# Attention on pairs of batches, with keys and values loaded linearly on 128 partitions and pooled values turned through DRAM

### What does this kernel compute?

```python
B, H, S, D = 8, 8, 576, 64            # batches, heads, queries, head size
k_p = k.reshape(B, H, 72, 8, D).mean(axis=3)       # eight keys become one
v_p = v.reshape(B, H, 72, 8, D).mean(axis=3)
scores = np.matmul(q, k_p.transpose(0, 1, 3, 2)) / np.sqrt(D)
attn = exp(scores - max); attn /= attn.sum + 1e-9
x = np.matmul(attn, v_p)              # then (4608, 512)
x = moe(x, noisy top-2 gate)          # 4608 tokens, 8 experts, hidden 1024
x = moe(x, top-1 gate)
```

### Which lines change?

Attention works on two batches at once. Keys of two batches (and then values) are read as one linear block over 128 partitions (16 heads times 8 parts of 72 rows), in three parts of 6 KB to a partition, into a ring of nine. Each partition then holds nine pooled positions. GpSimd does all the sums of the later pairs, VectorE those of the first pair. Keys are transposed nine positions to a pair, on 128 partitions. Pooled values are written to DRAM and read back with the 72 positions on partitions; the sync queue waits for the write in between. A tile now holds 64 queries of each of the two batches, and nine tiles make a pair. The scalar queue loads half of the first queries and the gates; the noise comes in one DMA later.

```diff
...
+J = S // HP
+JM = J - 1
+G = B // 2
+GRP = J
+CUT = 3
+RINGS = 9
...
+    pooled_v = nc.dram_tensor("pooled_v", (B, H, SP, D), F32, kind="Internal").ap()
...
-        kraw = put("kraw", [SP, 2, H, POOL * D])
-        vraw = put("vraw", [SP, 2, H, POOL * D])
+        ring = put("ring", [P, RINGS, CUT, POOL * D])
...
-        qb = put("qb", [P, 2, H, RQ * D])
-        qtail = put("qtail", [P, H, D])
-        ksum = put("ksum", [SP, H, 4 * D])
-        kp = put("kp", [SP, H, 2 * D])
-        kd = put("kd", [P, 2, H, SP])
-        vsum = put("vsum", [SP, H, 4 * D])
-        vp = put("vp", [SP, 2, H, OW])
-        vps = put("vps", [SP, DM])
+        qb = put("qb", [P, 2, H, JM * D])
+        qtail = put("qtail", [P, 2, H, D])
+        sums = put("sums", [P, GRP, 4 * D])
+        kp = put("kp", [P, GRP, 2 * D])
+        vpool = put("vpool", [P, GRP, D])
+        kd = put("kd", [P, 2, P, GRP])
+        vp = put("vp", [SP, 4, H, OW])
...
-            def keys_in(b):
-                if b == 2:
-                    sp.wait_ge(k0_sum1, 1)
-                elif b > 2:
-                    sp.wait_ge(ksum1, b - 2)
-                sp.dma_start(kraw[:, b % 2], k[b].rearrange("h (s r) d -> s h (r d)", r=POOL)).then_inc(k_loaded[b % 2], 16)
...
-                    sp.wait_ge(vsum1, b - 2)
-                sp.dma_start(vraw[:, b % 2], v[b].rearrange("h (s r) d -> s h (r d)", r=POOL)).then_inc(v_loaded[b % 2], 16)
...
-            def queries_in(b):
-                if b > 1:
-                    sp.wait_ge(qt_done, first(b - 2) + RQ + b % 2 + PRIMED)
-                sp.dma_start(qb[:, b % 2], q[b, :, 0:RQ * P].rearrange("h (p r) d -> p h (r d)", r=RQ)
-                             ).then_inc(q_loaded[b % 2], 16)
...
-
-            keys_in(0)
...
-            for m, g, o in ((0, w_gate, 0), (0, w_noise, E), (1, w_gate2, 0), (1, w_out2, E)):
...
-            keys_in(1)
+            def parts_in(g, of):
+                src = (k, v)[of][2 * g:2 * g + 2].rearrange("a h (s n) d -> (a h s) (n d)", n=GRP * POOL)
+                for t in range(CUT):
+                    n = 2 * CUT * g + CUT * of + t
+                    old = n - RINGS
+                    if old >= 2 * CUT:
+                        sp.wait_ge(sum1, old - 2 * CUT + 1)
+                    elif old >= CUT:
+                        sp.wait_ge(v0_sum1, old - CUT + 1)
+                    elif old >= 0:
+                        sp.wait_ge(k0_sum1, old + 1)
+                    size = CUT * POOL * D
+                    sp.dma_start(ring[:, n % RINGS].rearrange("p n d -> p (n d)"), src[:, t * size:(t + 1) * size]
+                                 ).then_inc(ring_loaded[n % RINGS], 16)
+
+            def tails_in(g):
+                for a, (top, end) in enumerate(sides):
+                    sp.dma_start(qtail[top:end, g % 2],
+                                 q[2 * g + a].rearrange("h (p j) d -> p h j d", j=J)[:, :, JM, :]
+                                 ).then_inc(tail_loaded[g % 2], 16)
+
+            def values_round(g):
+
+                if g:
+                    sp.wait_ge(vpool_ready, g)
+                else:
+                    sp.wait_ge(v0_ready, 1)
+                sp.dma_start(pooled_v[2 * g:2 * g + 2].rearrange("a h (s n) d -> (a h s) (n d)", n=GRP),
+                             vpool[:].rearrange("p n d -> p (n d)")).then_inc(v_written, 16)
+                sp.wait_ge(v_written, 16 * (g + 1))
+                if g >= 2:
+                    sp.wait_ge(pv_done, J * (g - 1) + PRIMED)
+                for e in range(2):
+                    b = 2 * g + e
+                    sp.dma_start(vp[:, b % 4, :, 0:D], pooled_v[b].rearrange("h s d -> s h d")).then_inc(v_back[b % 4], 16)
+
+            parts_in(0, 0)
+            parts_in(0, 1)
+            queries_in(sp, 0, JM // 2, JM, q0_loaded[1])
             tails_in(0)
-            values_in(1)
-            queries_in(1)
-            nz_of = nz[:].rearrange("p (g j) e -> p g j e", j=PR)
-            noise_of = noise.rearrange("(g a s) e -> g a s e", a=2, s=S)
-            for a in range(2):
-                j = a * (RQ + 1)
-                for g in range(B // 2):
-                    sp.dma_start(nz_of[:, g, j:j + RQ, :], noise_of[g, a, 0:RQ * P, :]
-                                 .rearrange("(p r) e -> p r e", r=RQ)).then_inc(noise_loaded, 16)
-                sp.dma_start(nz_of[a * HP:(a + 1) * HP, :, RQ, :], noise_of[:, a, RQ * P:S, :]
-                             .rearrange("g p e -> p g e")).then_inc(noise_loaded, 16)
-            for b in range(2, B):
-                keys_in(b)
-                if b % 2 == 0:
-                    tails_in(b // 2)
-                queries_in(b)
-                values_in(b)
+            values_round(0)
+            for g in range(1, G):
+                parts_in(g, 0)
+                if g >= 2:
+                    sp.wait_ge(qt_done, J * (g - 1) + PRIMED)
+                queries_in(sp, g, 0, JM, q_loaded[g % 2])
+                tails_in(g)
+                if g == 1:
+                    sp.dma_start(nz[:].rearrange("p (g j) e -> p g (j e)", j=J),
+                                 noise.rearrange("(g p j) e -> p g (j e)", g=G, j=J)).then_inc(noise_loaded, 16)
+                parts_in(g, 1)
+                values_round(g)
 
             def expert(g, e, w1, w2):
...
-            for b in range(1, B):
-                pool.wait_ge(k_loaded[b % 2], 16 * (b // 2 + 1))
-                pool.wait_ge(kp_done, 2 * b)
-                pool.tensor_tensor(ksum[:], kraw[:, b % 2, :, 0:4 * D], kraw[:, b % 2, :, 4 * D:8 * D], ALU.add).then_inc(ksum1, 1)
-                pool.wait_ge(v_loaded[b % 2], 16 * (b // 2 + 1))
-                if b == 1:
-                    pool.wait_ge(v0_ready, 2)
+            def halve(out_, a, n, done):
+                pool.tensor_tensor(out_, a[:, :, 0:n], a[:, :, n:2 * n], ALU.add).then_inc(done, 1)
+
+            def pool_pair(g, of):
+                for t in range(CUT):
+                    n = 2 * CUT * g + CUT * of + t
+                    pool.wait_ge(ring_loaded[n % RINGS], 16 * (n // RINGS + 1))
+                    halve(sums[:, t * CUT:(t + 1) * CUT], ring[:, n % RINGS], 4 * D, sum1)
+                pool.wait_ge(sum1, 2 * CUT * (g - 1) + CUT * of + CUT)
+                halve(sums[:, :, 0:2 * D], sums, 2 * D, sum2)
+                pool.wait_ge(sum2, 2 * (g - 1) + of + 1)
+                if of == 0:
+                    pool.wait_ge(kt_done, CUT * g + PRIMED)
+                    for c in range(2):
+                        halve(kp[:, :, c * D:(c + 1) * D], sums, D, kp_ready)
+                    pool.wait_ge(kp_ready, 2 * g)
                 else:
-                    pool.wait_ge(vp_ready, 2 * (b - 1))
-                pool.tensor_tensor(vsum[:], vraw[:, b % 2, :, 0:4 * D], vraw[:, b % 2, :, 4 * D:8 * D], ALU.add).then_inc(vsum1, 1)
-                pool.wait_ge(vsum1, b)
-                pool.tensor_tensor(vsum[:, :, 0:2 * D], vsum[:, :, 0:2 * D], vsum[:, :, 2 * D:4 * D],
-                                   ALU.add).then_inc(vsum2, 1)
-                pool.wait_ge(vsum2, b)
-                if b > 1:
-                    pool.wait_ge(pv_done, final(b - 2) + 1 + PRIMED)
-                pool.tensor_tensor(vp[:, b % 2, :, 0:D], vsum[:, :, 0:D], vsum[:, :, D:2 * D],
-                                   ALU.add).then_inc(vp_ready, 1)
-                pool.wait_ge(vt_done, b + PRIMED)
-                pool.tensor_tensor(vps[:].rearrange("p (h d) -> p h d", d=D), vsum[:, :, 0:D], vsum[:, :, D:2 * D],
-                                   ALU.add).then_inc(vp_ready, 1)
+                    pool.wait_ge(v_written, 16 * g)
+                    halve(vpool[:], sums, D, vpool_ready)
+                    pool.wait_ge(vpool_ready, g)
+
+            pool.wait_ge(v0_ready, 1)
+            for g in range(1, G):
+                pool_pair(g, 0)
+                pool_pair(g, 1)
...
+                    act.wait_ge(s_done, J * (g - 1) + PRIMED)
+                act.copy(kd[:, g % 2, :, t * CUT:(t + 1) * CUT].rearrange("p x n -> p n x"),
+                         bank[:, 0:CUT * P].rearrange("p (n x) -> p n x", x=P)).then_inc(kT_ready, 1)
 
             def values_out(b):
                 act.wait_ge(vt_done, b + 1 + PRIMED)
+                act.wait_ge(vw_done, b + PRIMED)
...
-            keys_out(0, 0)
-            keys_out(0, 1)
+            for t, bank in enumerate((psX[:, 0], psO[:, 0], psO[:, 1])):
+                keys_out(0, t, bank)
...
-                for b in range(B):
-                    if b and i in (first(b) - 5, first(b) - 4):
-                        keys_out(b, i - first(b) + 5)
-                    if i == (first(b) - 3):
+                if i == -1:
+                    for b in range(2):
                         values_out(b)
-                    if i == (first(b) - 2):
                         gated_out(b)
+                if later and step in (3, 4, 5):
+                    keys_out(g + 1, step - 3, psX[:, 0])
```

(219 more changed lines are left out.)

72 lines of the change are left out of this document (24 added, 48 removed).

### What did one profiled run look like?

One profiled execution on the slowest core, in us unless ns is written; L12 is line 12 of the kernel. 1 busy time (PEld: TensorE's weight loads), 2 busy tenths in 40 slices (PEclk: granted clock), 3 DMA queues, 4 the chain that ended last, 5 costly groups with the idle time before them and its releaser, 6 DMA issues.

```text
span 1915.9 us, 40742 instructions
## 1 busy us (share of the span) xinstructions
PE 1829.9 (96%) x11510; PEld 1494.0 (78%) x11564; DVE 569.8 (30%) x1214; ACT 501.4 (26%) x924; POOL 892.5 (47%) x847
## 2 busy tenths in 40 slices
PE   7998779999999999999999999998899999999997
PEld 4776558888888888888888888866788888788886
DVE  4677772222222222222222222203322222222221
ACT  3554342222222222222222222223222222122221
POOL 3667347263452633626337263151277537716210
PEclk9998989999999999999999999999699999999999
DMA  8886804243342422424325242154034323413100
GB/s 172 221 224 183 302 24 119 45 99 76 70 106 37 104 63 60 109 40 98 77 40 131 37 105 63 22 161 142 18 113 125 104 75 111 134 40 104 41 28 7
DMA packets 100664, 183.49 MB, mean 96 GB/s; under 512 B 19260, under 2 KB 27452, under 8 KB 100608
## 3 DMA queue, kind: packets, MB, share of 16 engines
q1 hardware_dynamic: 67808, 105.09, 19.3%
q0 software_dynamic: 24672, 58.75, 14.8%
q10 hardware_dynamic: 8128, 18.88, 2.9%
HBM read 137.05 MB, written 51.12 MB: 98 GB/s over the span
## 4 chain that ended last, share of the span: by engine, by line
PE 89%; DVE 4%; issue 2%; DMA 2%; POOL 1%; SPq 1%; ACT 0%; POOLq 0%; DVEq 0%; ACTq 0%
PE psQ L1199 12%; PE psQ L1201 12%; PE psS L1201 12%; PE psS L1200 12%; PE psS L1199 12%; PE psQ L1200 12%; PE psT L1228 5%; PE psX L1190 3%; PE psO L1141 2%; PE psT L1092 1%; PE psO L1268 1%; DMA vraw<-in_v_dram 1%; PE psS L1105 1%; PE psT L1051 1%; PE psS L1169 1%
## 5 line engine op out<-in xcount | busy, mean ns | idle before, releaser
L1199 PE MATMUL psS<-W,xh 128*128 x976 | 392.2, 402 | 6.1 <-DVE xl L932 4.5
L1199 PE MATMUL psQ<-W,hh 128*128 x976 | 393.6, 403 | 4.5 <-DVE hl L951 3.7
L1201 PE MATMUL psS<-W,xl 128*128 x976 | 384.5, 394 | 0.0
L1200 PE MATMUL psS<-W,xh 128*128 x976 | 383.8, 393 | 0.0
L1201 PE MATMUL psQ<-W,hl 128*128 x976 | 382.9, 392 | 0.0
L1200 PE MATMUL psQ<-W,hh 128*128 x976 | 381.0, 390 | 0.0
L531 POOL DMA_INDIRECT x<-y,scol x79 | 126.0, 1595 | 513.9 <-issue 260.9
L951 DVE TENSOR_TENSOR hl<-psT,hh 128x512 fp32r<-128x512 f32 x244 | 157.2, 686 | 629.7 <-ACT hh L701 629.7
L473 POOL TENSOR_TENSOR W<-raw,W 128x512 f32 x256 | 326.2, 1284 | 0.0
L687 ACT ACTIVATE y<-psQ,w_all 128x512 f32<-128x512 f32 x122 | 83.8, 687 | 618.2 <-PE psQ L1201 618.2
L1199 PEld LDWEIGHTS psS<-W,xh 128*128 128x128 f32 x976 | 184.9, 189 | 43.4 <-issue 7.6
(11 more groups left out here) (182 smaller groups left out, 1813.5 us busy)
## 6 DMA issues: line engine op xcount, KB each, us to landing
raw<-in_moe_w_dram SPq DMA_DIRECT2D x256, 256.0 KB, 2.7
kraw<-in_k_dram SPq DMA_DIRECT2D x8, 1152.0 KB
vraw<-in_v_dram SPq DMA_DIRECT2D x8, 1152.0 KB
x<-zeros SPq DMA_DIRECT2D x36, 256.0 KB, 2.8
x2t<-x ACTq DMA_DIRECT2D x36, 256.0 KB, 4.0
qb<-in_q_dram SPq DMA_DIRECT2D x8, 1024.0 KB, 11.6
x<-xa ACTq DMA_DIRECT2D x16, 512.0 KB, 7.0
xg<-x,gcol POOLq DMA_INDIRECT x122, 4.0
```

The lines of the kernel that those rows point to most:

```text
L1199: pe.matmul(o, a, hi, start=(c == 0), stop=False)
L1200: pe.matmul(o, a, lo, start=False, stop=False)
L1201: last = pe.matmul(o, b_, hi, start=False, stop=(c == count - 1))
```

### How long did it take before?

| | |
|---|---|
| median, three runs | 1913.93 us (1912.17 to 1927.12) |
| profiled execution: own time / span | 1917.98 us / 1915.9 us |
| busy: PE, DVE, ACT, POOL | 1829.9, 569.8, 501.4, 892.5 us |
| DMA, 20 to 60 us: share busy, rate | 0.90 to 0.91, 190 GB/s |
| DMA, 60 to 150 us | 0.83 to 0.85, 220 to 224 GB/s |
| DMA, 150 to 200 us | 0.62, 181 GB/s |
| granted clock of PE, 20 to 60 us and 150 to 250 us | 0.83 of full |
| the same, 60 to 150 us | 1.00 |
| POOL first sum of keys, 72x2048, between 60 and 220 us | 5 times 4532 ns |
| DVE rest of keys, between 60 and 220 us | 8.0 + 14.6 us |

### What was expected?

PE was taken to set attention's pace at 4.63 us a turn where nothing is late, with the experts unchanged. From 1914 us, 17 us of waits and 5 us at the start were subtracted, giving 1892 us, range 1878 to 1912.

### Did it help?

The kernel needs nearly the same time, 0.39% less.

| | before | after |
|---|---|---|
| median of 20 runs | 1923.53 us (1912.17 to 1940.24) | 1914.86 us (1912.06 to 1919.57) |
| profiled execution: own time / span | 1917.98 / 1915.9 us | 1918.84 / 1917.1 us |
| busy PE, DVE, ACT, POOL | 1829.9, 569.8, 501.4, 892.5 us | 1835.8, 546.3, 498.0, 855.5 us |
| first value product of attention ends | 39.4 us | 48.4 us |
| last one ends | 222.3 us | 224.2 us |

The kernel after is faster by 0.4%: ratio 0.9961, interval 0.9943 to 0.998. The three runs of before that were known ahead had a median of 1913.93 us, near the low end of its twenty. The runs of after lie much closer together, 7.5 us against 28 us. The two profiled executions happen to be within 1 us of each other, so a difference of the traces tells where time goes in each, and not what the medians differ by.

The account below looks back on a forecast made before the run.

Parts of the forecast that it names:

- 17 us of waits: In attention, three long turns priced against 4.63 us gave 20.7 us of waiting; 17 us of it was counted as gain.
- 5 us at the start: First tile's value product expected at about 35 us in place of about 40 us, through less pooling time and faster loads.
- the base: The time of the kernel before from which the forecast gains were subtracted, 1914 us.
- Slow loads and sums on 72 rows: Said to stand behind attention's waits: loads of 220 GB/s at 85% busy and POOL sums of 4.5 us each.
- The forecast pace of 4.63 us: Attention's turn where nothing is late, set by PE; should stay, with 32 score and 32 value products unchanged.
- The way to the other side: Late DRAM round costs 10 us at start, 8 us at each of three later pairs: 1926 us; slower by over 1%: 0.08.

### Why was the prediction wrong?

1892 us was forecast, in a range of 1878 to 1912 us, and 1914.86 us was measured; faster by over 1% had the largest chance, and it was 0.4%.

**Main cause of the outcome.** The change takes the second and third halving of the later keys off VectorE and gives them to GpSimd, and that is worth 17.2 us: with this part alone in the kernel before, the time was 1906.3 us against 1923.53 us. It then loses about 8 us at the start: with only the sums of the first values moved ahead of the first scores the kernel after took 1907.57 us, with only the first queries loaded before the values and the gates copied later 1906.33 us, against 1914.86 us. Linear loads, the work on pairs and the way through DRAM show no net gain beside it: these two repaired versions are level with the one part alone.

Set against the sum of the forecast (1914 less 17 us of waits less 5 us at the start), the step that failed by most is the start: 5 us of gain forecast, about 8 us of loss measured, some 13 of the 23 us missed. Nearly 10 more are the base, which was 1923.53 us and not 1914. The 17 us of waits agree with the 17.2 us only by luck, since they were counted from a misread chain and put down to another cause.

**The waits that could go.** The prediction read 9.4 + 2.9 + 8.4 = 20.7 us of lost time from the chain of waits and counted 17 us of it. This reading failed. The chain does not show every turn: between the value products at 144.92 and 158.99 us, and again between 171.13 and 184.20 us, there is one that it does not pass through (the timeline has them):

```profile
149.23 1.36 PE L1141 MATMUL psO<-vp,pT 72*64 72x81 f32 x32
...
175.91 1.35 PE L1141 MATMUL psO<-vp,pT 72*64 72x81 f32 x32
```

Each gap was two turns and was priced as one. From start to start of the products the three turns took 9.7, 7.5 and 8.2 us, 11.5 us over three times 4.63.

**What the waits came from.** Slow loads and sums on 72 rows were named. They were not it: with the old loads and even more 72-row sums on GpSimd the long turns were gone, none over 6.9 us where before had 10.8 and 9.3. In the trace of before VectorE's additions were held up by GpSimd's, both reading two operands from SBUF. Five groups took 2.5 us and the two that overlapped took 6.8 and 5.8 us, in the chain just in front of TensorE's transposes. That the profile named VectorE was stated, and then passed over. In the kernel after with the key sums back on VectorE, two GpSimd additions put beside them made them take 4.68 us in place of 2.78, and the median rose by 4.2 us.

**The loop in the kernel after.** The forecast pace of 4.63 us holds in the plain turns (4.4 to 4.9 us), but the 35 turns took 175.8 us against 182.9 us before, 7.1 us less where 17 us were counted. In each of the three later pairs two turns, which turn the pooled values and multiply them with the gates, took 5.1 to 5.8 and 6.1 us. One more turn took 8.7 us and the next 5.6 us, behind a pause of TensorE of 2.2 us for which the trace shows nothing that it waited for, and the very first turn took 8.0 us, with such a pause of 2.4 us between its value products.

**The start.** Five us were to be gained, by faster loads and sums. The old value, about 40 us for the first tile's product, was right (39.4 us), and so was the faster rate (302 GB/s in the first 22 us against 170 GB/s). But the product ended at 48.4 us, 9.0 us later. A term was missing: which load lands in which order, and what each in-order engine stands before. The first queries, on a queue of their own, landed 17.6 us after their issue beside 4.7 MB of keys and values; ScalarE then waited for the gates to 25.4 us; VectorE could have summed the values in 13.7 idle us and did it behind the first scores. The Trainium skill says, in DMA: Bandwidth & Descriptors, section Queues, rings and completion order, that each DMA engine goes round between the queues for which it has work; what is seen here agrees with that: in the first 22 us the two queues moved nearly as many packets, 1722 and 1427, but 5.58 MB against 1.06 MB, and a queue of its own did not bring the small load in first. With the first queries issued on the sync queue ahead of the values, their first transposes ran at 15.1 us in place of 21.8 us.

**The way to the other side.** It was said that a late round through DRAM could cost 10 us at the start and 8 us for each later pair. At the start TensorE waited 2.3 us for it, and in all later pairs together 0.6 us. In a version in which GpSimd began one pair's values 11 us later, because it first stood waiting for VectorE's key sums, the price was 6.4 us, so the size was about right and the condition was not met.

**The base.** The sum was taken from a median of three runs, 1913.93 us; over twenty the same kernel had 1923.53 us. From there the measured change is 8.7 us by the medians and 7.5 us by the ratio, 35 to 40% of the 22 us forecast.

**What stays open.** The profiled execution of before has two such collisions and is 5.6 us faster than its median; that the slower ones have more, and that this makes them scatter over 28 us, is argued and not seen. GpSimd began the addition at 151.35 us when its values landed, which suggests that the time of landing decides what collides. It fits that the kernel with the later key sums on GpSimd scattered over only 2.7 us in four runs, the kernel before beside it over 14.0 us in eight. How much of the 17.2 us is collision and how much VectorE's plain work no run separates. The two traces point to the collision: in before the two disturbed turns and those behind them were 10.8, 6.4, 9.3 and 5.9 us, together 14.0 us over four times 4.6, and the whole loop is 13.1 us longer than with the key sums on GpSimd. That leaves nothing for the five undisturbed groups, but it is one execution of each. The version of after that gave the sums back to VectorE without a GpSimd addition beside them was to tell (1923.82 us, 9.0 over after by the medians and 4.6 by the ratios), and was blurred by values that came late.

### What carries over to other kernels?

Where the trace shows VectorE and GpSimd holding each other up, as these additions from SBUF to SBUF did, they should not be put to work at the same time if one of them stands in front of the engine that sets the pace; look for the same instruction with two durations and see what ran beside the long one. When loads are made larger, write down in which order the first of them land and what each in-order engine waits for first, since here either of two small changes of order was worth 7 to 8 us, nearly half of the 17.2 us that the change had gained. Before turns are counted in a chain of waits, check against the timeline that the chain passes through each of them.

### What was not expected of the hardware?

An addition of 72x512 on VectorE that normally takes 0.64 us was held for most of a GpSimd addition of 72x2048: the pair took 5.60 us and ended 0.5 us after GpSimd's 4.77 us were over. With GpSimd additions of 2.4 us each the two VectorE additions took 3.00 us in place of 1.43.

TensorE paused within runs of its own instructions, with nothing to wait for in the trace, as here in the kernel after (chain of waits), and the next product ran at the lower clock (0.50 of full granted from 147.5 to 150.5 us):

```profile
142.98 2.20 issue
145.17 0.38 PE psT L1089 x2
...
148.14 2.36 PE psO L1145 x32
```

Such pauses of 1.0 to 2.7 us stand in most traces of this case, at changing places. Not all were followed by the lower clock: behind the one of 1.31 us at 98.26 us the next product took 1.29 us. No run was made to explain them.
